# Routed expert rounds: reordering VectorE's low parts around the placing and the search in the third and fourth round

## The edit

The third round (s = 2) gets a program of its own for VectorE. In it each low part stands one place further forward than in `around`: the first ahead of `place`, and the last two around the last `judge`, ahead of `close`. The fourth round (s = 3) keeps `around`, with low part 6 ahead of `close` and low part 7 right behind it, ahead of `again`; before, low part 6 stood behind `close` and low part 7 between `settle` and `remove`. The programs of the other engines are the same.

```diff
+            def third_round():
+
+                low_part(1, 0)
+                place(2)
+                spots(0, 2)
+                low_part(1, 1)
+                spots(2, KC)
+                low_part(1, 2)
+                find(3, 0)
+                low_part(1, 3)
+                judge(3, 0)
+                number(2)
+                find(3, 1)
+                low_part(1, 4)
+                judge(3, 1)
+                find(3, 2)
+                judge(3, 2)
+                find(3, 3)
+                low_part(1, 5)
+                judge(3, 3)
+                find(3, 4)
+                judge(3, 4)
+                find(3, 5)
+                low_part(1, 6)
+                judge(3, 5)
+                low_part(1, 7)
+                close(3)
+                again()
+                settle(3)
+                remove()
+
             def around(s):
...
                 find(s + 1, 5)
                 low_part(s - 1, 5)
-                if s == 2:
+                judge(s + 1, 5)
+                if s == 3:
                     low_part(s - 1, 6)
-                judge(s + 1, 5)
                 close(s + 1)
-                low_part(s - 1, 7 if s == 2 else 6)
+                low_part(s - 1, 7 if s == 3 else 6)
...
-            for s in range(2, E2 - 3):
+            third_round()
+            for s in range(3, E2 - 3):
                 around(s)
                 again()
                 settle(s + 1)
-                if s > 2:
+                if s > 3:
                     low_part(s - 1, 7)
                 remove()
```

## The computation

```python
x = attention(r, k, v, w, u)           # 3072 tokens x 384, a decaying state over the sequence
x = _moe_ref(x, domain_probs, w1, w2)  # 4 experts, all tokens through each, weighted sum

def _moe2_ref(x, w_gate, w1, w2):      # 8 experts, each token through one
    cap = N // E                       # 3072 // 8 = 384 tokens for an expert
    flat = (x @ w_gate).flatten()
    order = np.argsort(-flat)
    for idx in order:                  # best pairs first, until the expert is full
        tok, e = (int(idx) // E, int(idx) % E)
        if assigned[tok] >= 0 or counts[e] >= cap:
            continue
        assigned[tok] = e
        counts[e] += 1
    for e in range(E):
        mask = assigned == e
        out[mask] = np.maximum(x[mask] @ w1[e], 0.0) @ w2[e]
```

## Where the time went without the edit

| | |
|---|---|
| median of 3 runs | 1244.2 us (1240.7 to 1251.41) |
| profiled execution | 1245.09 us, span 1243.3 us |
| TensorE matmuls (PE) | 1180.0 us busy, 95% |
| VectorE (DVE) | 601.5 us, 48% |
| ScalarE (ACT) | 305.3 us, 25% |
| GpSimd (POOL) | 362.3 us, 29% |
| chain that ended last | PE 82%, DVE 10% |

### One profiled run, no edit

The page is one execution under the profiler, slowest core; times in us unless marked ns, Lnnn a source line. Parts: engine busy times, 40 slices in busy tenths (PEclk is TensorE's granted clock), DMA queues, the critical chain, the costliest instruction groups (busy, mean ns, idle before and its releaser), DMA issues.

```text
span 1243.3 us, 22835 instructions
## 1 busy us (share of the span) xinstructions
PE 1180.0 (95%) x8662; PEld 1057.5 (85%) x8662; DVE 601.5 (48%) x1612; ACT 305.3 (25%) x669; POOL 362.3 (29%) x286
## 2 busy tenths in 40 slices
PE   4778999999999999999999999999997989999997
PEld 3666999999899999999999999998786877888997
DVE  8998221222322222224444278787564656665511
ACT  5776111111111111111111111112102223333552
POOL 6676300004300000700000530000005545566884
PEclk9999999999999999999999999999997989999999
DMA  7776100001100000300000000000022333343531
GB/s 270 256 275 234 51 0 0 0 0 51 51 0 0 0 0 0 107 7 13 13 0 13 25 27 26 25 26 26 1 87 86 122 119 117 103 134 99 168 102 38
DMA packets 29714, 83.01 MB, mean 67 GB/s; under 512 B 3936, under 2 KB 8416, under 8 KB 29664
## 3 DMA queue, kind: packets, MB, share of 16 engines
q1 hardware_dynamic: 26592, 72.89, 17.4%
q0 software_dynamic: 3072, 9.44, 2.3%
HBM read 72.88 MB, written 9.44 MB: 66 GB/s over the span
## 4 chain that ended last, share of the span: by engine, by line
PE 82%; DVE 10%; issue 3%; POOL 2%; ACT 1%; DMA 0%; DVEq 0%; ACTq 0%; POOLq 0%
PE ps L1187 26%; PE ps L1189 25%; PE ps L1188 25%; PE ps L1308 2%; POOL w_lo L566 1%; DVE att L696 1%; DVE ks L663 1%; DVE onehot L914 1%; ACT att L368 1%; DVE st L678 1%; DVE own L686 1%; DVE xs L704 1%; PE ps L1322 1%; PE ps L1255 1%; DVE rs L668 1%
## 5 line engine op out<-in xcount | busy, mean ns | idle before, releaser
L1187 PE MATMUL ps<-w_hi,h_hi 128*128 128x384 f32 x904 | 311.1, 344 | 6.6 <-DVE h_lo L880 4.9
L747 DVE SCALAR_TENSOR_TENSOR h_lo<-ps,h_hi 128x512 fp32r<-128x512 f32 x176 | 121.5, 691 | 403.5 <-ACT h_hi L429 403.1
L1189 PE MATMUL ps<-w_hi,h_lo 128*128 128x384 f32 x904 | 305.2, 338 | 0.0
L1188 PE MATMUL ps<-w_lo,h_hi 128*128 128x384 f32 x904 | 304.5, 337 | 0.0
L1187 PE MATMUL ps<-xs,w_hi 128*128 (+2 forms) x768 | 295.1, 384 | 1.1 <-POOL xs L577 1.1
L1189 PE MATMUL ps<-xs,w_lo 128*128 (+2 forms) x768 | 293.0, 381 | 0.0
L1188 PE MATMUL ps<-xs,w_hi 128*128 (+2 forms) x768 | 292.8, 381 | 0.0
L429 ACT ACTIVATE h_hi<-ps 128x512 fp32r<-128x512 f32 x176 | 105.6, 600 | 626.2 <-PE ps L1189 626.2
L499 POOL TENSOR_TENSOR w_hi<-w_raw,zero_t 128x768 fp32r<-128x768 f32 x28 | 41.2, 1470 | 510.3 <-PE ps L1189 510.3
L566 POOL TENSOR_TENSOR w_lo<-w_raw,w_hi 128x768 fp32r<-128x768 f32 x64 | 116.1, 1835 | 246.4 <-ACT w_hi L449 246.1
L1187 PEld LDWEIGHTS ps<-w_hi,h_hi 128*128 128x128 f32 x904 | 170.5, 189 | 14.4 <-DVE h_lo L880 6.0
(11 more groups left out here) (176 smaller groups left out, 1065.5 us busy)
## 6 DMA issues: line engine op xcount, KB each, us to landing
w_raw<-experts SPq DMA_DIRECT2D x96, 384.0 KB, 3.3
rkv<-rkv_tok SPq DMA_DIRECT2D x24, 576.0 KB, 4.6
rk<-rk_t SPq DMA_DIRECT2D x24, 512.0 KB, 3.6
x_rows<-x_tok SPq DMA_DIRECT2D x4, 768.0 KB, 3.5
gate_two<-w_gate_rows SPq DMA_DIRECT2D x4, 384.0 KB, 3.1
w_raw<-w_gate_rows SPq DMA_DIRECT2D x8, 192.0 KB, 2.3
x_rows<-x_tok SPq DMA_DIRECT2D x8, 192.0 KB, 2.2
xg<-x_rows,idx POOLq DMA_INDIRECT x24
```

The costliest lines, as they stand in the source:

```text
L747: eng.scalar_tensor_tensor(out=h_lo[:, f % SLOTS, :], in0=ps[:, 4 + f % SLOTS, :], scalar=0.0, in1=h_hi[:, f % SLOTS, :].bitcast(fp32), op ...
L1187: eng.matmul(out, a_hi, b_hi_, start=first, stop=False)
L1188: eng.matmul(out, a_hi, b_lo_, start=False, stop=False)
L1189: return eng.matmul(out, a_lo, b_hi_, start=False, stop=last)
```

## Expected

TensorE was taken to bound the routed rounds, stopping only for VectorE's late low parts. Terms 5.1 + 3.7 + 1.6 - 0.4 = 10.0 us, with a little taken off, gave 1235 us, range 1229 to 1241.

## On the chip

New time over old: 0.9926, so faster.

| | before | after |
|---|---|---|
| median of 20 runs on the same chips | 1246.82 us | 1238.61 us (1231.77 to 1244.76) |
| ratio | | 0.9926, 95% interval 0.9903 to 0.9949 |
| profiled execution | 1245.09 us, span 1243.3 us | 1240.04 us, span 1238.2 us |
| TensorE waits for low parts in the third and fourth round | 8.6 us, six waits | 2.6 us, three waits |

A forecast was written before the change was run, and what follows sets the result against it.

The forecast's parts named there:

- Front of the third round: First low part ahead of the placing saves 3.5 us, second down product waits 0.85; with 2.5 us of clock, 5.1 us.
- The clock behind the long wait: Third round's front: 18 products taking 5.60 us at clock 0.51 return to full clock, 2.5 us back.
- End of the third round: Sixth to eighth low parts ahead of the closing remove turning waits of 0.42 and 1.67 us and 1.6 of slow clock: 3.7.
- Fourth round: At its end, turning waits of 0.3 and 1.27 us go; the front's 0.5 us wait may grow by 0.4.
- The feared case: Eighth low part delays the fourth round's settling, TensorE stalls, clock falls through the following round; gain eaten, about 1247 us.
- the clock behind the 1.67 us wait: Third round's end: slow clock behind the turning at 1039 us goes with the waits, some 1.6 us back.

## Looking back

### Why the prediction was right

The forecast was 0.74% less time, 1235 us against 1244.2, and the measured ratio is 0.9926. That the two agree to the digit is luck, since the interval of the measured gain runs from 0.51% to 0.97%; that the terms agree, below, is not. The main cause of the gain is that VectorE's low parts no longer stood behind other work of its program while TensorE waited for them: TensorE's waits for low parts in the two rounds fell from 8.6 to 2.6 us, and the clock that fell behind the two longest of them stayed full. From the third round's start to the end the profile is 10.44 us shorter, for a forecast sum of 10.0. Of the 10.44, 6.0 us are waits, 2.4 us the clock behind the longest wait, and about 1.5 us the clock behind the second longest; some 0.5 us are not attributed. The stages below are cut on VectorE, between the same instructions before and after.

- **Front of the third round, forecast 5.1 us (2.65 of waits and 2.5 of clock), measured 5.16.** The first low part moved ahead of the placing lets the first down product start 0.82 us behind the removal's last copy instead of 4.39, which is 3.57 us; 3.5 had been forecast. In return the second down product waits 0.63 us for the second low part, where 0.85 had been forecast. With the first low part moved alone and the second left behind all of the one-hot work, this second wait was 1.75 us and the front's gain 4.05 us.
- **The clock behind the long wait, forecast 2.5 us of that 5.1, measured 2.4 to 2.5.** Behind TensorE's wait of 4.44 us, 18 products took 5.60 us at a granted clock of 0.51, close to the lower of the two levels (1.2 and 2.4 GHz); after the change they take 3.23 us at 1.00. With the order of before and the wait filled with 24 products whose result is thrown away, and which left the start of the real ones where it was (4.39 us behind the removal's last copy), the 18 took 3.20 us and the front 12.55 us instead of 15.08. So idle time of TensorE was the reason for the slow clock; the DMA traffic in the wait was 363 GB/s in that run, against 382 before, and the clock full. The Trainium skill says in "TensorE: Matmul & The Clock Gate", Part 1, that a monitor sets the array's clock by how busy TensorE has been recently; the filled wait agrees, 3.20 us against 5.60.
- **End of the third round, forecast 3.7 us (two waits ahead of the turning of gathered rows, 0.42 and 1.67 us, and 1.6 us of slow clock behind them), measured 3.3 on VectorE.** Both waits are gone, the clock behind the turning is 1.00, and the eighth low part went into a wait of VectorE for TensorE, which shrank from 1.03 to 0.56 us. With the front left as it was and only the ends moved, the end took 24.87 us, the same as with the whole change (24.86), and the kernel took 1241.89 us against 1246.19. Measured on TensorE, between the matmuls that count the ranks for one round and for the next, the third round as a whole gains 9.03 us for a forecast 8.8 (5.1 and 3.7).
- **Fourth round, forecast 1.2 us net (waits of 0.3 and 1.27 us ahead of the turning go, 0.4 us comes back at the front), measured 0.94 on VectorE, and 0.86 more in the fifth round.** Both waits are gone. The price came where it had been expected: the wait ahead of the first down product grew from 0.51 to 1.05 us, since TensorE arrives earlier, and VectorE stands 0.78 us for the high part of the eighth piece, while TensorE waits for no low part there. The fifth round's gain is this round's too: before, VectorE waited 0.96 us for TensorE ahead of the fifth round's placing, after the change not at all, so TensorE's gain showed on VectorE one round later. Between TensorE's rank matmuls the fourth round is 1.27 us shorter and all that follows 0.13.
- **No later price.** From the sixth round's placing to the end, the kernel takes 126.80 us against 126.95. The feared case was that the eighth low part, standing ahead of the fourth round's settling, makes that late, so that TensorE stalls and the clock falls through the following round. It did not show: TensorE's granted clock is 1.00 in the fourth round and in the fifth (1077.24 to 1111.40 us), where TensorE is busy for 33.92 of 34.16 us.
- **The halves add up.** With only the front's low parts moved the kernel took 0.33% less, with only the ends' 0.44%; their sum is 0.77% beside the measured 0.74%. The intervals of the halves are 0.5% wide, so this is agreement and no proof. The stage times carry it: the front took 9.91 us with only the front's low parts moved and 9.92 with the whole change, the end 24.87 with only the ends' and 24.86 with the whole.

What was not exact is one term: the clock behind the 1.67 us wait in the third round's end, counted as a sure 1.6 us. It does not come every time. With that wait left as it was, in four executions, the clock fell behind it in three, and one time not: the end took 28.19 us in the kernel before, 28.19 with only the first low part moved, 29.33 with the long wait filled, and 26.69 with only the front moved, where the clock stayed full; so the clock cost 1.5 to 2.6 us or nothing. Why it stayed full in the one is not settled here. The Trainium skill notes in the same part that the monitor's window runs on its own and does not start anew with the kernel, so that the point of change varies between runs; three falls and one miss at the same wait would fit that, but no run here shows the window.

### What to carry to other kernels

Where an engine takes its work strictly in the order of its program, look at each wait of the engine that bounds, and ask whether the short operation it waits for had its input long before; here an operation of 0.55 us stood behind 3.6 us of work that nobody was yet waiting for. Price a stall of TensorE by its length and, if it is long, by the slow products behind it; here 4.4 us of wait cost 6.9. And read a small change stage by stage between marks of the same instruction: the spans of the two profiles differ by 5.1 us, the stages by 10.4, and the timed runs by 9.2.

### What the hardware showed that was not expected

Ahead of the third round, in work that is the same in all kernels, the six profiled executions reached the copy that ends the second round's removal between 1002.21 and 1011.23 us, though at the same copy two removals earlier they lay within 1.7 us (927.90 to 929.59). The stretch between took 73.1 us at a granted clock of 0.88, 74.8 to 75.0 at 0.84 (three executions), 78.6 at 0.78 and 82.6 at 0.73. That spread is as large as the whole gain, and it may be part of why runs of one kernel lie 13 us apart (1231.77 to 1244.76 us after the change, with mean clocks of 0.991 and 0.981).

A wait's length alone did not tell whether the clock falls. Behind the fourth round's wait of 1.27 us (four executions) and behind one of 1.75 us (first low part moved alone) it stayed at 1.00, at the same wait of 1.67 us it fell in three executions of four, and at 4.4 us it fell both times.
